# Experts and dense layer in one block, with the first dense tile's rows gathered ahead of the last expert tile's end

## What was changed

Both stages stand in one block. The buffers of the dense stage share memory in other ways: `gy`, `yo`, `yT`, `xin` and others lie over `xall`, `ghi` and `glo` over the experts' `hhi` and `hlo`, and the combined rows overwrite the gathered ones. The six dense tiles take the rows in rotated order: the first takes those of the last and of the first chunk of 64 tokens of each batch, which stand in the first two tiles of the last expert at the latest. GpSimd issues the first tile's gathers once `NEED` expert tiles are stored (the first two tiles of the last expert among them), and all later gathers once all are stored. The gathers of a later tile wait for the transposes of the tile before (`zr_filled`), no longer for its combination. The last expert tile's turned result is drained by ScalarE alone. `w_out` is split behind the first dense tile's turns, in all four quarters.

```diff
+                V.scalar_tensor_tensor(out=table[:, NEED:NEED + 1], in0=cf[:, 3, E - 1:E], scalar=2.0, in1=cf[:, a, E - 1:E],
+                                       op0=ALU.add, op1=ALU.min)
...
@@ GpSimd, behind the weight loads @@
+                def rows_there(tiles_stored, n):
+                    pool.wait_ge(y_stored, tiles_stored * 16)
+                    nc.gpsimd.tensor_tensor(mark[:, :], unit[:, :], unit[:, :], ALU.mult).then_inc(may_gather, 1)
+                    pool.wait_ge(may_gather, n)
+
+                for n in range(ND):
+                    if n == 0:
+                        rows_there(number(pool, NEED, 1, MALL), 1)
+                    if n == 1:
+                        rows_there(number(pool, STA + E, E, MALL), 2)
+                    for r in range(RD):
+                        t = (n * RD + r - BP) % NT
+                        if n > 0:
+                            pool.wait_ge(zr_filled[r % 2], (n - 1) * KZ + r // 2 + 1)
+                        for x in range(2):
+                            pool.indirect_dma_start(gy[:, r, x, :], None, ys,
+                                                    bass.IndirectOffsetOnAxis(ap=slots[x][:, t:t + 1], axis=0)
+                                                    ).then_inc(gathered[r], 16)
...
@@ ScalarE @@
-                turned_y(total, number(act, LAST, 1, MALL))
-
-                act.wait_ge(raw_loaded, 16 * 2 * E)
-                nc.scalar.copy(whi[1][:, 0:WC // RD], raw[:, 0:WC // RD]).then_inc(wout_hi, 1)
-                act.wait_ge(y_stored, total * 16)
-                nc.scalar.copy(all_stored[:, :], unit[:, :])
...
+                def first():
+                    left = number(act, LAST, 1, MALL)
+                    for r in range(RE):
+                        turned_y(total, left, r)
+                    turned_z(0)
+                    act.wait_ge(three_set, 1)
+                    for r in range(RD):
+                        act.wait_ge(raw_loaded, 16 * 2 * E)
+                        part = slice(r * WC // RD, (r + 1) * WC // RD)
+                        nc.scalar.copy(whi[1][:, part], raw[:, part]).then_inc(wout_hi, 1)
...
@@ VectorE @@
-                    low(0)
-                    combine(0, 0)
-                    low(1)
-                    combine(0, 1)
-                    turned(0, 0, 1)
-                    combine(0, 2)
-                    combine(0, 3)
-                    turned(0, 2, 3)
-                    low(2)
-                    low(3)
...
+                    for r in range(RD):
+                        combine(0, r)
+                    turned_z(0, *range(RD))
+                    for r in range(RD):
+                        low(r)
...
@@ TensorE @@
+                def dense_down(n, f):
                     if isinstance(n, int) and n == 0 and f == 0:
                         pe.wait_ge(wout_ready, RD)
+                        for r in range(RE):
+                            pe.wait_ge(y_drained[r], total + 1)
...
                 def first():
-                    turn(0, 0, 1, 2, 3)
+                    turn_y(total)
+                    turn_z(0, 0, 1, 2, 3)
                     pe.wait_ge(w_ready, E + 1)
```

More of the change, by code:

```diff
@@ L859, in mixture @@
     MALL = (2 * N + E * TE) // TE
-    TIL, STA, LAST, PAD, ROW = 0, E, 2 * E + 1, 2 * E + 2, 3 * E + 2
+    TIL, STA, LAST, NEED, PAD, ROW = 0, E, 2 * E + 1, 2 * E + 2, 2 * E + 3, 3 * E + 3
     TS, TA = NT - 3 * BP, NT - BP
@@ L883, in mixture, with again @@
         share = [sb(f"share{i}", [P, NT]) for i in range(2)]
-        xin = sb("xin", [PR, RE, DM])
-        zpad = sb("zpad", [PR, RE, DM])
+        zThi = sb("zThi", [P, JD, TD], F32R)
+        zTlo = sb("zTlo", [P, JD, TD], F32R)
+        zpad = zThi[0:PR, :, 0:DM].bitcast(F32)
+        used = [0]
+        def again(parts, *shape):
+            n = 1
+            for d in shape:
+                n *= d
+            used[0] += n
+            flat = xall[0:parts, used[0] - n:used[0]]
+            if len(shape) == 3:
+                return flat.rearrange("p (a b c) -> p a b c", a=shape[0], b=shape[1])
+            return flat.rearrange("p (a b) -> p a b", a=shape[0])
+        gy = again(P, RD, 2, DM)
+        tb = again(P, 2, TD)
+        gf = again(P, 2, TD)
+        yo = again(P, RD, DM)
+        yT = again(P, JD, TE)
+        xin = again(PR, RE, DM)
+        yb = yo[0:PR, 0:RE, :]
+        three = sb("three", [P, 1])
+        mark = sb("mark", [P, 1])
+        may_gather = sem("may_gather")
         unit = sb("unit", [P, 1])
-        all_stored = sb("all_stored", [P, 1])
         dif = sb("dif", [P, NT])
@@ L1108, in mixture @@
             hlo = sb("hlo", [P, JF, TE], F32R, c=xc)
-            yT = xall[:, 0:JD * TE].rearrange("p (j t) -> p j t", j=JD)
-            yb = xall[0:PR, JD * TE:JD * TE + RE * DM].rearrange("p (r d) -> p r d", r=RE)
+            GR = 4
+            ghi = hhi[:, :, :].rearrange("p f t -> p (f t)")[:, 0:GR * TD].rearrange("p (g t) -> p g t", g=GR)
+            glo = hlo[:, :, :].rearrange("p f t -> p (f t)")[:, 0:GR * TD].rearrange("p (g t) -> p g t", g=GR)
             HB = 2
@@ L1124, in mixture, with tiles, first_t @@
             y_stored = sem("y_stored")
+            gathered = [sem(f"gathered{r}") for r in range(RD)]
+            half_sum = sem("half_sum")
+            combined = sem("combined")
+            three_set = sem("three_set")
+            wout_ready = sem("wout_ready")
+            zr_filled = [sem(f"zr_filled{b}") for b in range(2)]
+            zhi_done = [sem(f"zhi_done{b}") for b in range(2)]
+            zr_drained = [sem(f"zr_drained{b}") for b in range(2)]
+            g_filled = [sem(f"g_filled{b}") for b in range(2)]
+            relu_done = [sem(f"relu_done{b}") for b in range(2)]
+            g_drained = [sem(f"g_drained{b}") for b in range(2)]
+            ghi_done = sem("ghi_done")
+            glo_done = sem("glo_done")
+            o_filled = [sem(f"o_filled{r}") for r in range(RD)]
+            o_drained = [sem(f"o_drained{r}") for r in range(RD)]
+            o_stored = sem("o_stored")
+            LAG = 2
+            KZ = RD // 2
+            KG = JF2 // 2
+            def tiles(eng, body, before):
+                before()
+                body(0, True)
+                with eng.Fori(1, ND - 1) as n:
+                    body(n, True)
+                body(ND - 1, False)
             block = xc.enter_context(nc.Block())
+            def first_t(r):
+                return (r - BP) % NT
             def number(eng, col, lo, hi):
@@ L1183, in _, with results @@
                     store(total - 2 + last)
+                def results(n, chunks):
+                    for r in range(RD):
+                        sp.wait_ge(o_drained[r], n + 1)
+                        for half in range(2):
+                            b = BP * half + r % BP
+                            sp.dma_start(out[bass.ds(chunks[r // BP] * C + b * S, C), :],
+                                         yo[C * half:C * half + C, r, :]).then_inc(o_stored, 16)
+                results(0, (NCH - 1, 0))
+                with sp.Fori(1, ND) as n:
+                    results(n, (n * 2 - 1, n * 2))
+                sp.wait_ge(o_stored, 16 * 2 * NT)
             @block.scalar
@@ L1190, in turned_x, with turned_y @@
                         nc.scalar.copy(xThi[:, j, :], bank[TB + j][:, 0:TE]).then_inc(xhi_done[j], 1)
[L1192 to L1195, removed]
+                def turned_y(n, stored, r):
+                    act.wait_ge(y_turned[r], n + 1)
+                    if r == 0:
+                        wait(act, y_stored, stored * 16)
+                    nc.scalar.copy(yb[:, r, :], bank[TB + r][0:PR, 0:DM]).then_inc(y_drained[r], 1)
                 turned_x(1)
@@ L1205, in body @@
                         if f == 0:
-                            turned_y(T, stored)
+                            turned_y(T, stored, 0)
                     turned_x(T + 2)
@@ L1215, in _, with turned_z, dense @@
                     body(stored + 1, stored)
-                turned_y(total, number(act, LAST, 1, MALL))
-                act.wait_ge(raw_loaded, 16 * 2 * E)
-                nc.scalar.copy(whi[1][:, 0:WC // RD], raw[:, 0:WC // RD]).then_inc(wout_hi, 1)
-                act.wait_ge(y_stored, total * 16)
-                nc.scalar.copy(all_stored[:, :], unit[:, :])
+                def turned_z(m):
+                    for r in range(RD):
+                        b = r % 2
+                        act.wait_ge(zr_filled[b], m * KZ + r // 2 + 1)
+                        nc.scalar.copy(zThi[:, :, r * P:(r + 1) * P], bank[2 + b][:, 0:DM].rearrange("p (j t) -> p j t", j=JD)
+                                       ).then_inc(zhi_done[b], 1)
+                def first():
[8 more added lines that the diff above has]
+                        nc.scalar.copy(whi[1][:, part], raw[:, part]).then_inc(wout_hi, 1)
+                def dense(n, nxt):
+                    for f in range(JF2 + 1):
```

(158 more changed lines are left out.)

## What the kernel has to compute

```python
def _moe_ref(x, w_gate, w_noise, noise, w1, w2):
    ...                                   # top2 experts of each row, softmax weights top2_w
    for e in range(E):
        for k in range(2):
            mask = top2[:, k] == e
            h = np.maximum(x[mask] @ w1[e], 0.0)          # w1 (8, 384, 1024)
            out[mask] += top2_w[mask, k, None] * (h @ w2[e])
    return out.astype(np.float32)

def _moe2_ref(x, w_in, w_out):
    h = x @ w_in                                          # (384, 2048)
    relu6 = np.clip(h + 3.0, 0.0, 6.0)
    g = h * relu6 / 6.0
    return (g @ w_out).astype(np.float32)                 # (2048, 384)
```

## The kernel as it stood

| | |
|---|---|
| median of 3 runs | 1298.33 us (1291.36 to 1302.45) |
| profiled execution: time, span | 1300.1 us, 1298.1 us |
| TensorE busy, VectorE, ScalarE, GpSimd | 93%, 37%, 28%, 33% |
| TensorE busy in 840 to 850 us, 850 to 860, 860 to 870, 870 to 880, 880 to 900 | 10.00, 3.22, 1.80, 5.26, 19.90 us |
| granted TensorE clock in the same stretches | 1.00, 0.78, 0.50, 0.53, 1.00 |
| the first dense tile's eight gathers: first issue, last issue, landing of the last | 859.3, 870.0, 873.1 us |
| GpSimd's last weight split ends, load of `w_out` issued | 816.6, 816.9 us |

### Its profile

One profiled execution on the slowest core, in us unless ns is written; L12 is line 12 of the kernel. 1 busy time (PEld: TensorE's weight loads), 2 busy tenths in 40 slices (PEclk: granted clock), 3 DMA queues, 4 the chain that ended last, 5 costly groups with the idle time before them and its releaser, 6 DMA issues. The chain is left out here.

```text
span 1298.1 us, 34238 instructions
## 1 busy us (share of the span) xinstructions
PE 1207.1 (93%) x14720; PEld 1149.2 (89%) x14721; DVE 474.1 (37%) x1118; ACT 365.0 (28%) x755; POOL 427.3 (33%) x525
## 2 busy tenths in 40 slices
PE   4899989999569999999999999949999999999998
PEld 4898989999569999998999999938989898989897
DVE  5433333534543323223232232244343434343432
ACT  3222222321512222222222222232232323232322
POOL 3635433557535707072525435242101010100000
PEclk9899999979779999999999999969999999999999
DMA  4335334445376142331314140421111101110101
GB/s 145 81 102 140 107 100 131 129 134 176 107 253 222 39 135 74 113 129 45 135 51 135 38 148 26 147 79 44 37 37 30 42 25 36 36 36 0 24 1 24
DMA packets 86204, 113.63 MB, mean 88 GB/s; under 512 B 57007, under 2 KB 63007, under 8 KB 85721
## 3 DMA queue, kind: packets, MB, share of 16 engines
q1 hardware_dynamic: 68361, 52.56, 14.9%
q0 software_dynamic: 12624, 47.19, 10.7%
q10 hardware_dynamic: 5120, 12.39, 3.0%
HBM read 73.50 MB, written 38.61 MB: 86 GB/s over the span
## 5 line engine op out<-in xcount | busy, mean ns | idle before, releaser
L1262 DVE SCALAR_TENSOR_TENSOR hlo<-mbank,hhi 128x270 fp32r<-128x270 f32 x192 | 84.5, 440 | 321.8 <-ACT hhi L1204 321.8
L1204 ACT ACTIVATE hhi<-mbank 128x270 fp32r<-128x270 f32 x192 | 76.2, 397 | 326.8 <-PE mbank L1314 326.8
L1325 PE MATMUL mbank<-hhi,whi 128*128 128x270 f32 x576 | 167.4, 291 | 0.0
L1325 PE MATMUL mbank<-hlo,whi 128*128 128x270 f32 x576 | 165.7, 288 | 0.0
L1325 PE MATMUL mbank<-hhi,wlo 128*128 128x270 f32 x576 | 165.6, 288 | 0.0
L1134 POOL TENSOR_TENSOR whi<-raw,unit 128x6144 fp32r<-128x6144 f32 x8 | 83.4, 10423 | 246.5 <-PE mbank L1325 230.7
L1513 DVE SCALAR_TENSOR_TENSOR xall<-xall,mbank 128x512 f32<-128x512 f32 x96 | 66.1, 689 | 237.0 <-ACT xall L1449 237.0
L1449 ACT ACTIVATE xall<-mbank,three 128x512 f32<-128x512 f32 x96 | 66.0, 687 | 268.9 <-PE mbank L1548 268.9
L1411 POOL DMA_INDIRECT xall<-expert_out,slots x48 | 48.2, 1004 | 277.7 <-DVE xall L1472 227.1
L1562 PE MATMUL mbank<-whi,ghi 128*128 128x384 f32 x384 | 131.3, 342 | 0.1
L1562 PE MATMUL mbank<-wlo,ghi 128*128 128x384 f32 x384 | 129.9, 338 | 0.0
(11 more groups left out here) (236 smaller groups left out, 2158.4 us busy)
## 6 DMA issues: line engine op xcount, KB each, us to landing
raw<-in_moe_w POOLq DMA_DIRECT2D x14, 1536.0 KB, 10.1
xin<-expert_in SPq DMA_DIRECT2D x25, 405.0 KB, 3.6
expert_out<-xall SPq DMA_DIRECT2D x24, 405.0 KB, 3.2
inverse_blocks<-F SPq DMA_DIRECT2D x12, 512.0 KB, 4.4
qT<-in_q ACTq DMA_DIRECT2D x9, 512.0 KB, 6.3
out<-xall SPq DMA_DIRECT2D x48, 96.0 KB, 2.1
vin<-in_v ACTq DMA_DIRECT2D x10, 384.0 KB, 5.4
kin<-in_k ACTq DMA_DIRECT2D x9, 384.0 KB, 3.8
```

What stands on the lines that cost most here:

```text
L1204: nc.scalar.activation(hhi[:, f, :], bank[UB + b][:, 0:TE], ACT.Relu).then_inc(hhi_done[b], 1)
L1262: nc.vector.scalar_tensor_tensor(out=hlo[:, f, :], in0=bank[UB + b][:, 0:TE], scalar=0.0, in1=hhi[:, f, :].bitcast(F32), op0=ALU.max, op1= ...
L1325: last = nc.tensor.matmul(bank[YB + j][:, 0:TE], w[par][:, WH + f * DM + j * P:WH + f * DM + (j + 1) * P], h[:, f, :], start=(f == 0 and n ...
```

## A guess before measuring

TensorE was taken to bound the kernel on both sides of the seam, where it is nearly idle. Down products 13.3 us earlier, less 0.5 us for the clock, gave 1285.5 us, in 1281 to 1292.

## On the chip

Change in run time: -1.6%.

The changed kernel takes 1277.08 us (median of 4 runs, 1274.16 to 1278.74), the kernel before 1298.62 us in the same comparison: a ratio of 0.984, 95% interval 0.981 to 0.987. The forecast named the right place and mechanism, and its size was too small.

What follows compares the result with a forecast made beforehand.

Steps and rivals of the forecast that it cites:

- What bounds the kernel there: Seam between experts and dense layer: TensorE nearly idle 24.4 us, behind last store, meeting, eight gathers, combining and turning.
- the early gathers: At the seam: first gathers need the store issued at 835.4; eight at 1.3 us end near 849, last landing near 852.
- the meeting of the engines: At the seam: the blocks' meeting, taken off TensorE's chain together with store and gathers; no size of its own.
- VectorE's order: At the seam: four combinations of about 1.2 us, then low parts; first dense matmul at about 860.6, 16 us earlier.
- What goes back: First dense tile: splitting w_out delays the third up product; down products 10.6 us behind first dense matmul, against 8.0 before.
- the size of the seam's gain: At the seam: down products come at 871.2 in place of 884.5, 13.3 us earlier, before 0.5 us off for the clock.
- the 0.5 us for the clock: Around the seam: the new pause may keep TensorE's clock at half a little longer; 0.5 us taken off the gain.
- A term put at nothing: Remaining dense tiles: they keep their matmuls, and gathers have over 14 us before the combination that reads them.
- The feared way to end slower: Five dense tiles: later gathers, held until the previous tile's transposes, come late; some 5 us wait each, about 1310 us.

## Afterwards

### Why the prediction was too cautious

**What bounds the kernel there, and the main cause: right.** The forecast said that TensorE, nearly idle for 24 us between the expert and the dense stage, waits for a chain of the last expert tile's store, eight gathers in a row and the combining and turning of their rows, and that the early gathers take most of that chain away. The main cause of the gain is the early gathers: they begin as soon as the last expert's second tile is stored, and the eight of them are issued before the last expert tile is finished. With everything else of the change in place but the gathers waiting for all stores, the kernel took 1296.2 us, the same as the 1295.4 of the kernel before beside it (ratio 1.002, 0.998 to 1.005), and the seam, from the end of the last expert matmul to the first down product of the dense layer, was 33.0 us against 17.5 in the mean of three traces of the changed kernel.

**Merging the blocks: next to no gain by itself.** The forecast listed the meeting of the engines among the things taken off the chain. The meeting was all but hidden behind the last store. Without it but with late gathers, the first gather was issued 6.4 us behind the last expert matmul, against 7.2 us with it. The single block is what makes it possible to issue gathers inside the expert stage. With gathers early and only TensorE's first turns waiting for the last store, the seam was 21.0 us: of the 15.6 us taken off the seam, the turns' wait for the last store is worth about 3.5 and the gathers, with their landing and the combinations that follow them, the other 12.

**VectorE's order: right, with a size off.** The forecast had VectorE make four combinations after the last expert tile and then the low parts of the turned rows, with the third turn waiting for the first of these: this is the order of the trace. A combination was put at 1.2 us, as most of them took in the kernel before, while GpSimd was issuing gathers. With no gather being issued the four start 0.98 us apart (0.41 and 0.62 us of work each). The first dense matmul came 7.4 us behind the last expert matmul where 8.5 were forecast, and 0.9 of the 1.1 us are the combinations.

**What goes back: right.** ScalarE and VectorE split w_out behind the turns, so the third up product waits for VectorE; the forecast had the down product 10.6 us behind the first dense matmul, and it was 10.3. With VectorE's low parts all but left out it was 8.3.

**The step that failed: the size of the seam's gain.** The sum took 13.3 us off the seam and gave 0.5 back for the clock, 12.8 in all. The mean of two traces of the kernel before is a seam of 33.2 us, that of three of the changed kernel 17.5: 15.6 us. The combinations are 0.9 of the difference. The kernel before itself was dearer than its one trace said: in its second trace TensorE took 1.4 us more at the half rate behind the long pause, which adds 0.7 to the mean. And the 0.5 us for the clock were not lost. TensorE did run its first dense matmuls at the half rate a little longer than in the first trace of before (groups of three 1.42, 1.28 and 1.25 us apart, then 0.70, against 1.42, 1.28 and 0.80), but the third up product waited for VectorE anyway, so this fell into that pause: from the first dense matmul to the first down product it was 10.3 us in each of the three traces of the changed kernel, with a pause of 1.88, 1.84 and 2.10 us. Over the seam as a whole the granted clock was 0.81, 0.81 and 0.90 in these, and 0.63 and 0.60 in the two traces of before.

**A term put at nothing.** From the first down product to the end all six traces of the changed code take 412.0 to 412.3 us, the two of before 413.5 and 413.6: 1.4 us less. The forecast said that the remaining dense tiles keep their matmuls, and put nothing for them. The interval from one dense tile's turns to the next tile's is 69.1 to 69.2 us before and 68.9 to 69.0 after. What shortens it by some 0.2 us a tile wasn't tested.

**The base and the range.** The forecast subtracted from the median of three executions, 1298.33 us, and gave a range of 11 us whose lower end left 17.3 us of gain. Over 46 executions the kernel before has a median of 1296.1 us (1286.9 to 1304.7). The base was thus 2.2 us too high. The miss of 8.4 us (1285.5 forecast, 1277.1 measured) is 2.8 us of the seam, 2.2 of the base, 1.4 of the dense tiles and 2.0 that no stretch accounts for. With the seam alone put right the forecast would have been 1282.7, still within its range; no single term took it out.

The spread that hides such sizes sits ahead of the seam. The instructions of the attention stage are the same in all kernels, and the time to the first expert matmul went from 357.7 to 368.7 us over eight traces, from 357.7 to 368.0 in those with the changed code; the experts took 481.8 to 486.6 us. In the two first traces the stretch ahead of the experts happened to be 6.3 us shorter after the change, which made the gain look like 21.9 us. By the stretches that the change alters it is 15.6 + 1.4 = 17.0 us, and on another chip six executions of the changed kernel against eleven of the other gave 16.8 us (1279.28 against 1296.08).

**What stays open.** All executions together give 19.0 us, 2 more than the 17.0. On one chip the changed kernel's four executions were 20.9 us below those of the kernel before, and there two variants of it, one with late gathers and one with only the first turns held until the last store, lost some 6 us more than their seams did. So it isn't excluded that the changed kernel's attention stage runs slightly faster. Against it stand the trace of the changed code with VectorE's low parts of w_out all but left out, which had it as slow as before (368.0 us), and the kernel with late gathers, which has the same layout and was no faster than before. What sets the length of the attention stage from one execution to the next is open.

**The feared way to end slower** was that gathers now held until the transposes of the tile before would come late. It did not occur: in the second dense tile they were issued from 986.0 to 997.9 us, and TensorE waited for nothing in that stretch.

### What to carry to other kernels

When a stage reads scattered rows of the one before, choose the order of its tiles so that the first one needs rows that are ready early, and put its gathers into the tail of the producing stage; a meeting of the engines that ends together with a store cost at most 0.8 us by itself here, but it keeps such gathers from being issued. Do not set a gain of 1% against three executions of each kernel: cut both traces at events that the change can move, and compare stretch by stretch, with a second trace of the unchanged kernel to see which stretches move by themselves. A wait that is made longer inside another wait costs nothing: before pricing a slower clock, see whether the engine waits behind it. Time an operation at a moment when its neighbours are as they will be.

### What the runs showed of the hardware

**VectorE's subtraction slows GpSimd's gather issues.** While VectorE made the low parts of w_out (854.3 to 861.1 us), most of GpSimd's issues of the changed kernel took 1.36 to 1.57 us in place of 0.95:

```profile
854.09 0.95 POOL L1223 DMA_INDIRECT xall<-expert_out,slots  x1 [0.30 <-issue]
855.34 1.57 POOL L1223 DMA_INDIRECT xall<-expert_out,slots  x1 [0.30 <-issue]
857.22 1.36 POOL L1223 DMA_INDIRECT xall<-expert_out,slots  x1 [0.30 <-issue]
...
862.23 0.95 POOL L1223 DMA_INDIRECT xall<-expert_out,slots  x1 [0.31 <-issue]
```

The issue that was already under way when the first subtraction began (854.09) kept its 0.95. With the low parts cut to 16 columns none of the eight took over 0.98 us. The Trainium skill's page "SBUF — State Buffer", section "Who interferes with whom", says that a VectorE instruction with two SBUF inputs contends with a GpSimd instruction that reads SBUF. These issues agree with it if they read their row numbers there, which the traces don't show. Nothing waited for these gathers.

**The other way round** a combination's multiplication took 0.52 to 0.61 us where it began 0.5 to 0.6 us into a gather's issue (three times in the kernel before, three times in the one with late gathers), and 0.41 to 0.42 us without any issue beside it. It isn't slowed by every issue: the fourth multiplication in the kernel with late gathers began 0.06 us into an issue and took 0.42, and the second one in the kernel before began 0.9 us into one and took 0.41.

**Stores from a strided source took longer.** The zero rows now come from a part of another buffer in which each row of 384 numbers stands apart. The page of the profile counts 89085 DMA packets in place of 86204, SyncE's seven pad stores stretch over 16.5 us in place of 9.3, and the second expert tile's turn waits 0.83 us for its rows (1.71 and 0.76 in the two other traces of the changed kernel), which it did not before. No run changed the source alone:

```profile
358.46 16.51 SPq L925 DMA_DIRECT2D expert_in<-zThi  x7
```
